# Earlier constants and one long scan in the setup of an attention stage, and results sent by token tile in the expert stage behind it

### Which function is being tuned?

```python
# attention, per step t
m_new = np.maximum(f_gate[:, :, t] + m, i_gate[:, :, t])
f_stab = np.exp(f_gate[:, :, t] + m - m_new)
i_stab = np.exp(i_gate[:, :, t] - m_new)
C = f_stab * C + i_stab * outer(v_t, k_t);  n = f_stab * n + i_stab * k_t
y[:, :, t] = sigmoid(o_gate[:, :, t]) * (C @ q_t) / max(abs(n . q_t), 1)
# experts: capacity N // E, greedy by the sorted router logits
out[mask_e] = np.maximum(x[mask_e] @ w1[e], 0.0) @ w2[e]
# shared gated layer
y = (sigmoid(x @ w_gate) * (x @ w_val)) @ w_out
```

### Which lines change?

In the setup the running maximum G is made by one scan over all 768 positions, which is cut at each chunk's start by an added -3e38, then a second scan over the 6 chunks for `m_prev`, and one maximum of the two. Constants (`C`, `psU`, the cut, the rows of ones in `expL`) are set before the gates arrive, partly on another engine; the whole memset of `expR` goes, and its copies now write all 128 partitions. ScalarE makes the row selector and the copies of tile 0's turned q and k first, and the roundings of g and G behind them. Only the two kinds of rows that are read in another layout go through DRAM; the other two go straight from SBUF to `expL`. TensorE turns both halves of tile 0 and makes its scores before the tables, which now lie in another PSUM bank. In the expert stage a semaphore for each token tile is raised after its last matmul; the first two tiles are copied on it, and GpSimd sends each tile when its own copy is done.

```diff
@@ -61,6 +61,7 @@
     ig = sb("ig", [BH, S], F32)
     fg = sb("fg", [BH, S], F32)
     keep = sb("keep", [BH, S], F32)
+    cut = sb("cut", [BH, S], F32)
     Fc = sb("Fc", [BH, S], F32)
     g = sb("g", [BH, S], F32)
     G = sb("G", [BH, S], F32)
...
@@ -84,7 +85,7 @@
     o_raw = sb("o_raw", [P, R, H, D], F32)
     expL = sb("expL", [P, RE, P], F32R)
     expR = sb("expR", [P, RE, H, P], F32R)
-    own_row = sb("own_row", [G1, H], F32)
+    own_row = sb("own_row", [P, H], F32)
     wr = sb("wr", [P, 3, E], F32)
 
 
...
@@ -162,13 +163,13 @@
                 sp.dma_start(dst[:, j, :, 0:D], src[ct // NC, ct % NC]).then_inc(arrives[j], 16)
 
         def load_rows(ct):
-            j = ct % RE
+            j, b, tokens = ct % RE, ct // NC, slice(ct % NC * P, (ct % NC + 1) * P)
             if ct >= RE:
                 sp.wait_ge(e_done, 2 * (ct - RE) + 2)
-            rows = rows_v[ct // NC, ct % NC]
+            heads = slice(b * H, (b + 1) * H)
             for kind in range(2):
-                sp.dma_start(expL[kind * H:(kind + 1) * H, j, :].bitcast(F32), rows[2 + kind]).then_inc(rows_in[j], 16)
-            sp.dma_start(expR[G1:G1 + 2, j].bitcast(F32), rows[0:2]).then_inc(rows_in[j], 16)
+                sp.dma_start(expL[kind * H:(kind + 1) * H, j, :].bitcast(F32), split_tab[heads, 2 + kind, tokens].bitcast(F32)).then_inc(rows_in[j], 16)
+            sp.dma_start(expR[G1:G1 + 2, j].bitcast(F32), rows_v[b, ct % NC]).then_inc(rows_in[j], 16)
 
         def store(ct):
             sp.wait_ge(x_ready, ct + 1)
...
@@ -180,12 +181,12 @@
             load(ct)
         sp.dma_start(wr[:, 0:2, :], wr_full).then_inc(s_wr, 16)
         sp.dma_start(wr[0:TAIL, 2, :], w_router[2 * P:DM, :]).then_inc(s_wr, 16)
-        for kind in range(4):
-            sp.wait_ge((s_hi, s_lo, s_hi, s_lo)[kind], (1, 1, 2, 2)[kind])
+        for kind in range(2):
+            sp.wait_ge(*((s_hi, 2), (s_lo, 2))[kind])
             sp.dma_start(gate_rows[kind].rearrange("b h s -> (b h) s"), split_tab[:, kind, :].bitcast(F32)).then_inc(s_tab, 16)
-        sp.wait_ge(s_tab, 64)
-        sp.wait_ge(s_zero, 1)
         sp.wait_ge(s_rows, 2)
+        sp.wait_ge(s_sel, RE)
+        sp.wait_ge(s_tab, 32)
         for ct in range(RE):
             load_rows(ct)
         for ct in range(2, R):
...
@@ -209,43 +210,43 @@
             ins.then_inc(s_chain, 1)
             dve.wait_ge(s_chain, count[0])
 
+        link(dve.memset(cut[:, :], 0.0))
+        link(dve.memset(by_chunk(cut)[:, :, 0:1], -3e38))
+        dve.memset(C[:, :, :], 0.0).then_inc(s_zero, 1)
+        dve.memset(psU[:, :], 0.0).then_inc(s_zero, 1)
         dve.memset(m_prev[:, 0:1], -1e30)
         link(dve.memset(keep[:, :], 1.0))
         link(dve.memset(by_chunk(keep)[:, :, 0:1], 0.0))
 
         dve.wait_ge(s_gates, 32)
         link(dve.tensor_tensor_scan(Fc[:, :], keep[:, :], fg[:, :], 0.0, ALU.mult, ALU.add))
-        link(dve.tensor_tensor(g[:, :], ig[:, :], Fc[:, :], ALU.subtract))
-
-        for c in range(NC):
-            lo, hi = c * P, (c + 1) * P
-            dve.tensor_tensor_scan(G[:, lo:hi], g[:, lo:hi], g[:, lo:hi], m_prev[:, c:c + 1], ALU.max,
-                                   ALU.max).then_inc(s_G, 1)
-            dve.wait_ge(s_G, c + 1)
-            link(dve.tensor_tensor(m_prev[:, c + 1:c + 2], Fc[:, hi - 1:hi], G[:, hi - 1:hi], ALU.add))
+        dve.tensor_tensor(g[:, :], ig[:, :], Fc[:, :], ALU.subtract).then_inc(s_g, 1)
+        dve.wait_ge(s_g, 1)
+
+
+        link(dve.tensor_tensor_scan(G[:, :], cut[:, :], g[:, :], -3e38, ALU.add, ALU.max))
         g_end = by_chunk(G)[:, :, P - 1:P]
         mp = m_prev[:, 0:NC].unsqueeze(2)
-
-        dve.tensor_tensor(by_chunk(wint), mp.to_broadcast([BH, NC, P]), by_chunk(G), ALU.subtract).then_inc(s_presub, 1)
+        link(dve.tensor_tensor_scan(m_prev[:, 1:], by_chunk(G)[:, :, P - 1], by_chunk(Fc)[:, :, P - 1], -1e30, ALU.max, ALU.add))
+        dve.tensor_tensor(by_chunk(G), by_chunk(G), mp.to_broadcast([BH, NC, P]), ALU.max).then_inc(s_G, 1)
+
         dve.wait_ge(s_hi, 1)
+        dve.tensor_tensor(split_tab[:, 3, :], g[:, :], split_tab[:, 2, :].bitcast(F32), ALU.subtract).then_inc(s_lo, 1)
+        dve.wait_ge(s_G, 1)
+        dve.wait_ge(s_hi, 2)
         dve.scalar_tensor_tensor(split_tab[:, 1, :], G[:, :], -1.0, split_tab[:, 0, :].bitcast(F32), ALU.mult,
                                  ALU.subtract).then_inc(s_lo, 1)
-        dve.wait_ge(s_hi, 2)
-        dve.tensor_tensor(split_tab[:, 3, :], g[:, :], split_tab[:, 2, :].bitcast(F32), ALU.subtract).then_inc(s_lo, 1)
+        dve.tensor_tensor(by_chunk(wint), mp.to_broadcast([BH, NC, P]), by_chunk(G), ALU.subtract).then_inc(s_presub, 1)
         dve.tensor_tensor(by_chunk(wst), by_chunk(g), g_end.to_broadcast([BH, NC, P]), ALU.subtract).then_inc(s_presub, 1)
         dve.tensor_tensor(beta[:, :].unsqueeze(2), mp, g_end, ALU.subtract).then_inc(s_presub, 1)
-        dve.wait_ge(s_rows, 1)
-        dve.memset(expL[G1:G1 + 2, :, :].bitcast(F32), 1.0).then_inc(s_zero, 1)
 
         dve.wait_ge(s_bexp, 2)
         dve.wait_ge(const["ready"], const["count"])
         for c in range(NC):
             dve.tensor_scalar(dbeta[:, c, :], ident[0:BH, 0:BH], beta[:, c:c + 1], None, ALU.mult).then_inc(s_dbeta, 1)
-        dve.memset(C[:, :, :], 0.0).then_inc(s_zero, 1)
-        dve.memset(psU[:, :], 0.0).then_inc(s_zero, 1)
-        dve.wait_ge(s_wT, 2)
         for n, dst in enumerate((W_INT, W_ST)):
-            src = psS[n][:, 0:NC * BH].rearrange("p (c b h) -> p b c h", c=NC, b=B)
+            dve.wait_ge(s_wT, 2)
+            src = psX[:, n * NC * BH:(n + 1) * NC * BH].rearrange("p (c b h) -> p b c h", c=NC, b=B)
             dve.tensor_copy(dst[:, :, :].rearrange("p (b c) h -> p b c h", b=B), src).then_inc(s_tables, 1)
         dve.wait_ge(s_bT, 1)
         for half in range(2):
...
@@ -254,7 +255,7 @@
             dve.tensor_copy(BETA[rows, :, :].rearrange("p (b c) g -> p b c g", b=B),
                             src[:, :, :, :, half]).then_inc(s_tables, 1)
         dve.wait_ge(s_tables, 4)
-        dve.wait_ge(s_zero, 3)
+        dve.wait_ge(s_zero, 2)
 
         def probabilities(ct, half):
             if half == 0:
...
@@ -334,10 +335,6 @@
         dve.wait_ge(lg_copied, CT)
 
     def scalar(act):
-        act.wait_ge(s_G, NC)
-        act.activation(split_tab[:, 0, :], G[:, :], ACT.Copy, scale=-1.0).then_inc(s_hi, 1)
-        act.activation(split_tab[:, 2, :], g[:, :], ACT.Copy).then_inc(s_hi, 1)
-
         def copy_qk(ct, half):
             act.wait_ge(t_done, 2 * ct + half + 1)
             if half == 0 and ct >= 2:
...
@@ -368,16 +365,23 @@
                 decays(ct, half)
             open_gates(ct)
 
+        act.wait_ge(s_own, 3)
+        for j in range(RE):
+            act.activation(expR[:, j], own_row[:, :].unsqueeze(2).to_broadcast([P, H, P]), ACT.Copy).then_inc(s_sel, 1)
+        for half in range(2):
+            copy_qk(0, half)
+        act.wait_ge(s_g, 1)
+        act.activation(split_tab[:, 2, :], g[:, :], ACT.Copy).then_inc(s_hi, 1)
+        act.wait_ge(s_G, 1)
+        act.activation(split_tab[:, 0, :], G[:, :], ACT.Copy, scale=-1.0).then_inc(s_hi, 1)
         act.wait_ge(s_presub, 1)
         act.activation(wint[:, :], wint[:, :], ACT.Exp).then_inc(s_wexp, 1)
         act.wait_ge(s_presub, 3)
         act.activation(beta[:, :], beta[:, :], ACT.Exp).then_inc(s_bexp, 1)
         act.activation(wst[:, :], wst[:, :], ACT.Exp).then_inc(s_bexp, 1)
-        act.wait_ge(s_own, 3)
-        act.wait_ge(s_rows, 2)
-        for j in range(RE):
-            act.activation(expR[0:G1, j], own_row[:, :].unsqueeze(2).to_broadcast([G1, H, P]), ACT.Copy).then_inc(s_sel, 1)
-        open_tile(0)
+        for half in range(2):
+            decays(0, half)
+        open_gates(0)
         for ct in range(CT):
             if ct + 1 < CT:
                 open_tile(ct + 1)
...
@@ -398,7 +402,9 @@
         pool.memset(onesf[:, :], 1.0).then_inc(s_init, 1)
 
         pool.memset(expL[:, :, :].bitcast(F32), 0.0).then_inc(s_rows, 1)
-        pool.memset(expR[:, :, :, :].bitcast(F32), 0.0).then_inc(s_rows, 1)
+        pool.wait_ge(s_rows, 1)
+        pool.memset(expL[G1:G1 + 2, :, :].bitcast(F32), 1.0).then_inc(s_rows, 1)
+        pool.wait_ge(s_rows, 2)
         pool.memset(v_aug[:, :, :, D:DV], 1.0).then_inc(s_init, 1)
         pool.memset(x_sb[:, :, DM:], 0.0).then_inc(s_init, 1)
         pool.wait_ge(s_init, 5)
...
@@ -418,10 +424,10 @@
             pool.affine_select(out=d, in_=d, compare_op=ALU.is_ge, fill=0.0, base=0, pattern=[[0, HS], [1, P]],
                                channel_multiplier=-1).then_inc(d_ready, 1)
 
+        pool.wait_ge(s_init, 6)
         for half in range(2):
             mask(0, half)
         pool.wait_ge(s_tables, 4)
-        pool.wait_ge(s_init, 6)
         weigh_v(0)
         for ct in range(CT):
             if ct + 1 < CT:
...
@@ -506,27 +512,27 @@
 
         pe.wait_ge(const["ready"], const["ident_count"])
         pe.wait_ge(s_init, 2)
```

(38 more changed lines are left out.)

### Where does the old version spend its time?

One profiled execution on the slowest core, in us unless ns is written; L12 is line 12 of the kernel. 1 busy time (PEld: TensorE's weight loads), 2 busy tenths in 40 slices (PEclk: granted clock), 3 DMA queues, 4 the chain that ended last, 5 costly groups with the idle time before them and its releaser, 6 DMA issues.

```text
span 871.5 us, 17744 instructions
## 1 busy us (share of the span) xinstructions
PE 809.1 (93%) x6536; PEld 778.0 (89%) x6536; DVE 530.0 (61%) x1357; ACT 295.9 (34%) x554; POOL 133.0 (15%) x157
## 2 busy tenths in 40 slices
PE   2999999942699999999999999999999999999994
PEld 2999999941699999999999999999999999999994
DVE  6787878867657655755674576557646652652221
ACT  4455555421313421332243124213421432342221
POOL 4424343332001010101011001101010100101001
PEclk9999999955699999999999999999999999999998
DMA  6778887342302300310140013004101300320000
GB/s 115 144 156 173 172 164 161 76 122 79 117 1 74 100 23 21 108 46 23 48 123 15 8 50 122 23 3 124 45 23 48 118 13 17 102 71 24 1 1 23
DMA packets 135458, 62.63 MB, mean 72 GB/s; under 512 B 115120, under 2 KB 128688, under 8 KB 135408
## 3 DMA queue, kind: packets, MB, share of 16 engines
q1 hardware_dynamic: 132720, 53.31, 25.8%
q0 software_dynamic: 2688, 8.65, 2.7%
HBM read 52.90 MB, written 9.04 MB: 71 GB/s over the span
## 4 chain that ended last, share of the span: by engine, by line
PE 89%; DVE 5%; DMA 1%; issue 1%; ACT 1%; SPq 1%; POOL 1%; ACTq 0%; DVEq 0%; POOLq 0%
PE ps L1249 42%; PE psOut L1295 14%; PE ps L1272 12%; PE psI L473 4%; PE psR L1208 4%; PE psS L462 3%; PE psT L444 2%; PE psJ L479 2%; PE psX L504 2%; PE psE L454 1%; PE psU L489 1%; PE psX L498 1%; PE psR L1237 1%; DMA shared<-x_dram,idx 1%; PE psR L1226 1%
## 5 line engine op out<-in xcount | busy, mean ns | idle before, releaser
L1249 PE MATMUL ps<-x_hi,Wgv 128*128 128x384 f32 x960 | 266.0, 342 | 0.2
L1249 PE MATMUL ps<-x_lo,Wgv 128*128 128x384 f32 x576 | 193.8, 336 | 0.0
L1249 PEld LDWEIGHTS ps<-x_hi,Wgv 128*128 128x128 f32 x960 | 175.2, 188 | 0.9 <-DVE x_lo L966 0.9
L1295 PE MATMUL psOut<-Wo,h_hi 128*128 128x320 f32 x576 | 127.8, 308 | 0.0
L1106 ACT ACTIVATE h_hi<-ps 128x384 fp32r<-128x384 f32 x96 | 47.2, 492 | 185.9 <-DVE ps L973 185.9
L1249 PEld LDWEIGHTS ps<-x_lo,Wgv 128*128 128x128 f32 x576 | 108.3, 188 | 0.0
L1272 PE MATMUL ps<-h_hi,W 128*128 128x384 f32 x384 | 105.1, 344 | 0.0
L1295 PEld LDWEIGHTS psOut<-Wo,h_hi 128*128 128x128 f32 x576 | 99.0, 188 | 0.0
L1249 PE MATMUL ps<-x_hi,W 128*128 128x384 f32 x320 | 90.0, 346 | 0.5 <-DVE x_lo L957 0.5
L1295 PE MATMUL psOut<-Wo,h_lo 128*128 128x320 f32 x288 | 88.9, 309 | 0.0
L973 DVE TENSOR_TENSOR ps<-prod,ps 128x384 f32<-128x384 f32 x96 | 53.8, 561 | 44.9 <-PE ps L1249 42.2
(11 more groups left out here) (187 smaller groups left out, 1235.9 us busy)
## 6 DMA issues: line engine op xcount, KB each, us to landing
raw<-in_moe_w_dram SPq DMA_DIRECT2D x16, 512.0 KB, 4.0
raw<-in_moe_w_dram SPq DMA_DIRECT2D x16, 480.0 KB, 3.6
raw<-in_moe_w_dram SPq DMA_DIRECT2D x16, 256.0 KB, 3.8
q_raw<-in_q_dram SPq DMA_DIRECT2D x24, 160.0 KB, 2.8
k_raw<-in_k_dram SPq DMA_DIRECT2D x24, 160.0 KB, 3.4
v_aug<-in_v_dram SPq DMA_DIRECT2D x24, 160.0 KB, 3.5
o_raw<-in_o_gate_dram SPq DMA_DIRECT2D x24, 160.0 KB, 3.6
x_dram<-x_sb SPq DMA_DIRECT2D x24, 160.0 KB, 2.3
```

The source lines that it names most:

```text
L1249: ins = pe.matmul(out_ap, parts(w, cols), x[:, a, :], start=(k == 0), stop=(k == len(passes) - 1))
L1295: ins = pe.matmul(psOut[t][:, 0:DM], x[:, PS + s, cols], Wo[:, f, w, :], start=(f == 0 and n == 0), stop=(f == M2 - 1 and n == 2))
```

### What were the times without the change?

| | before |
|---|---|
| time, median of 3 runs | 876.18 us (875.91 to 876.71) |
| the profiled execution: own time / span | 873.39 us / 871.5 us |
| TensorE matmul / weight load busy | 809.1 us (93%) / 778.0 us (89%) |
| VectorE / ScalarE / GpSimd busy | 530.0 (61%) / 295.9 (34%) / 133.0 us (15%) |
| chain that ended last, TensorE's share | 89% |
| write of the split gate rows to DRAM, issue to landing | 1.8 us |

### What happened to the run time?

Change in run time: +1.5%.

The changed kernel took 892.50 us (median of 4 runs, 882.46 to 904.44) against 876.04 us (4 runs, 873.50 to 876.71). The longest run, 904.44 us, lies 2.5% above the shortest and counts as a slow run, so it is left out of the comparison: the other three have a median of 890.12 us, 14.1 us more than the kernel before, with a ratio of 1.0154 (95% interval 1.0097 to 1.0211).

The account below looks back on a forecast made before the run. TensorE, busy for 93% of the span, was taken to bound the kernel. Setup 0.4 plus tail 1.6 gave 2.0 us (0.23%) saved, so 874.2 us, range 872.6 to 876.0.

Parts of the forecast that it names:

- The change can act only where TensorE is idle: Whole kernel: TensorE, busy for 93% of the span, carries the chain of waits, so only setup and tail can change.
- The way to a slower time that was named: Setup: ScalarE's in-order queue delays rounding g and G, gate tables 3 to 4 us late, about 878 us; slower 0.07.
- The setup's gain of 0.4 us: Before the loop: first exponents near 18.9 against 19.1; tile 0's scores already made, TensorE enters some 0.4 us earlier.
- The tail's gain of 1.6 us: After the last matmuls: token tile 0's copy need not wait for two others; all three sends shift about 1.6 us.

### Why was the prediction wrong?

The main cause of the loss is SyncE's issue time. The row loads straight from SBUF take 0.65 us of its in-order queue each instead of 0.32, 0.66 us more in each of the 24 tiles. The queue runs out of slack, a weight piece for the expert stage goes out late, ScalarE waits for it ahead of the next q and k copies, and TensorE idles for 1 to 2 us; behind such a pause the granted clock fell to its lower level for two or three tiles. With the direct loads alone the kernel before went from 873.6 to 886.7 us. The changed kernel was 14.1 us slower than the kernel before (890.1 against 876.0 us); with only its row loads put back on the DRAM path it was 1.3 us slower (874.9 against 873.6), and with the direct loads kept but, from tile 3 on, issued by ScalarE 2.1 us (876.1 against 874.0).

Point by point:

- **"The change can act only where TensorE is idle: the setup before the first attention products, and the tail after the last matmul."** This step failed. TensorE is busy in the loop because SyncE's loads come just in time. In the kernel before, ScalarE had already waited 2.67 us for a weight piece near 68 us, of which TensorE saw 0.24 us; with that piece issued 1.2 us later in its tile the changed kernel's TensorE saw 1.64. The row loads run once for each tile, so their price belonged to the loop. The forecast had put them in the setup alone, at the price of the old loads, and the loop at nothing: it measured 13.1 us with the direct loads alone.
- **The way to a slower time that was named** was gate tables 3 to 4 us late, 878 us. The first exponents came 0.9 us late (20.07 against 19.13); the time went elsewhere.
- **The setup's gain of 0.4 us** became a loss: the first products on VectorE began 0.92 us late (24.52 against 23.60). The order of ScalarE's work was read rightly (the rounding of G was forecast to end at 13.2 us and ended at 13.6, the selector on 128 partitions having taken 0.6 us more). What was missed were the first two direct loads, 1.50 us of queue instead of 0.62: with the rows through DRAM the first products began at 23.54 us, level with the kernel before. Even so, with the rows through DRAM the rest of the change, setup and tail, took 874.9 us where the tail alone took 872.2, so the setup costs some 2.7 us, a rough figure beside the scatter of these runs. With the scores of tile 0 put back behind the tables that stayed (875.2 us).
- **The tail's gain of 1.6 us** was right in its mechanism: 1.2 us in the profile of the changed kernel, and 1.4 us between medians with the tail alone, within that run's uncertainty.
- **Spread.** With tile 0's scores made early, and the direct loads either replaced or moved to ScalarE, four of 20 runs took 880 to 886 us, and the one of them that was profiled kept TensorE's slow level until 55 us; with the scores behind the tables none of 10 did, nor any of 10 with the tail alone. That the early scores cause the late start of the clock is likely by these counts, not shown: why the level rises in one run at 25 us and in another at 55 us, with TensorE busy in both, stays open.
- **Also open:** a nearly equal load of SyncE's queue by extra DRAM loads (0.30 us for each of two more loads a tile) cost 6.1 us, the direct loads 13.1 us. So the issue time is shown to cost this way, but not to be the whole price. The rest may be when in the loop the pause falls; no run told it apart.

The parts add up to 13.1 (direct rows) + 2.7 (setup) - 1.4 (tail) = 14.4 us, against 14.1 measured. Each is a difference of medians of runs that scatter by several us, so that they agree so closely is in part luck.

### What carries over to other kernels?

A DMA queue that issues for every tile is an engine with a budget: add up its issue times for one tile, beside the longest wait it still has, before a transfer is changed "only" in its source. Skipping the round trip through DRAM was meant to save latency in the setup; here it saved none (first exponents at 20.07 us, against 19.08 with the rows through DRAM and the same setup), and it doubled the issue time in every tile. Where a queue has no slack, move issues to another engine's queue first; and price a new pause of TensorE at its length and at the clock that it may lose.

### What did the runs show of the hardware?

- An 8-partition, 512-byte row load took 0.65 us of SyncE's queue from SBUF and 0.32 us from DRAM, with the same destination; issued by ScalarE, from SBUF, it took 0.63 us. The Trainium skill, "DMA: Bandwidth & Descriptors", section "Issuing engines are not separate DMA queues", says that starting DMAs on several engines saves only the time to initiate them, "which is usually small relative to the DMA itself". The traces agree that the time to initiate was what the move to ScalarE's queue took off SyncE, but here it was not small: the loss against the kernel before fell from 14.1 to 2.1 us.
- A pause of TensorE was followed within 0.7 to 1.5 us by the lower clock level, 0.50, in three profiles: a pause of 1.64 us in the changed kernel, 1.17 us with the direct loads alone, 1.24 us with the extra DRAM loads. The level stayed low for 31, 17 and 17 us although TensorE was busy throughout, and the longest stretch, with its pause, cost about 16 us. But a second pause of 1.19 us with the direct loads alone left the clock at 1.00. What sets the two apart, no run shows.
- At the start the fast level came at 25 us in the kernel before and at about 33 us with the direct loads alone. With tile 0's scores made early it came by 33 us in one profile (direct loads issued by ScalarE) and at 55 to 56 us in two (the changed kernel; its rows through DRAM), with TensorE busy from 18 to 20 us on, but for gaps of under 1 us, in each. The Trainium skill, "TensorE: Matmul & The Clock Gate", Part 1, says that "the default state is throttled, and activity releases the throttle"; the traces agree with the slow start (0.77 us for a matmul that later takes 0.48), and do not tell what kept it so long.
